# Attention and two feed-forward layers: where the softmax denominators are applied

### What does this kernel compute?

```python
scores = scale * np.matmul(q, k.transpose(0, 1, 3, 2))
keep = is_sink | in_window            # 4 sinks, and the last 128 keys
scores = np.where(keep, scores, -1000000000.0)
scores = scores - np.max(scores, axis=-1, keepdims=True)
a = np.exp(scores)
a = a / (np.sum(a, axis=-1, keepdims=True) + 1e-09)
attn = np.matmul(a, v)
...
h = x @ w_in                          # layer 1
y = (h * np.clip(h + 3.0, 0.0, 6.0) / 6.0) @ w_out
h = y @ w2_in                         # layer 2
out = (h * (1.0 / (1.0 + np.exp(-1.702 * h)))) @ w2_out
```

### Which lines change?

The widened inverses, their transposes and the side tiles go. GpSimd multiplies the probabilities in place by their inverse denominators, one multiplication a step, and TensorE transposes them after that. The product with the values then needs no scaling, and ScalarE copies it to x. The transposes come one group later (lag 4 in place of 2), as does the product with the values (6 in place of 4); the output gets a second PSUM bank. The loads of one unit (a pair of heads of one batch) are made in 6 issues in place of 11, the first two loads of the down weights stand behind all of them, and a warming loop at the start turns once in place of 3 times.

```diff
-    RAW_PARTS = [(i * QK // 4, (i + 1) * QK // 4) for i in range(4)]
-    RAW_LANDED, V_LANDED = 16 * len(RAW_PARTS), 16 * 7
+    RAW_PARTS = [(0, QK // 2), (QK // 2, QK)]
+    RAW_LANDED, V_LANDED = 16 * len(RAW_PARTS), 16 * 4
-    D_LAG, T_LAG, S_LAG, V_LAG, X_LAG = 2, 2, 4, 4, 6
+    D_LAG, T_LAG, V_LAG, X_LAG = 2, 4, 6, 6
...
         def out_at(k, h, lo, hi):
-            return psum[h * DH:(h + 1) * DH, 6, lo * HALF:hi * HALF]
+            return psum[h * DH:(h + 1) * DH, 6 + group_slot(k), lo * HALF:hi * HALF]
...
                 load_raw(n)
                 if n in (2, 3):
                     load_up(0, n - 2)
-                elif n in (4, 5):
-                    load_down(0, n - 4)
                 load_values(n)
+            for p in range(2):
+                load_down(0, p)
...
# GpSimd
-            def widen(it, k):
-                g = groups(it, k)
-                pool.wait_ge(inverted, g + 1)
...
+            def scale(it, k):
+                pool.wait_ge(inverted, groups(it, k) + 1)
+                pool.sem_inc(scale_begun, 1)
+                for j in range(2):
+                    tile = probs[:, ring(k + j), :, :]
+                    pool.tensor_tensor(tile, tile, denominator[:, group_slot(k), j, :].unsqueeze(2).to_broadcast([P, 2, WIDTH]),
+                                       ALU.mult).then_inc(scaled, 1)
...
-            unrolled([once_a_group(D_LAG, widen)], first_weights)
+            unrolled([once_a_group(D_LAG, scale)], first_weights)
...
# ScalarE
-            def sides_to_sbuf(it, k):
...
+            def outs_to_x(it, k):
+                act.wait_ge(out_ready, groups(it, k) + 1)
...
+                act.activation(flat[:, at:at + 2 * P], outs_at(k), ACT.Copy).then_inc(x_copied, 1)
...
-            unrolled([once_a_group(S_LAG, sides_to_sbuf), once_a_group(0, exps_of_step), once_a_group(T_LAG, transposed_to_sbuf),
-                      once_a_group(0, lambda it, k: exps_of_step(it, k + 1))], first_splits)
+            unrolled([once_a_group(0, exps_of_step), once_a_group(T_LAG, transposed_to_sbuf),
+                      once_a_group(0, lambda it, k: exps_of_step(it, k + 1)), once_a_group(X_LAG, outs_to_x)], first_splits)
...
# VectorE
-            def normalise(it, k):
...
-                dve.tensor_tensor(flat[:, at:at + 2 * P], outs_at(), sides[:, group_slot(k), :], ALU.mult).then_inc(x_copied, 1)
...
+            unrolled([once_a_group(0, lambda it, k: mask(0, it, k)), once_a_group(D_LAG, denominators),
+                      once_a_group(0, lambda it, k: mask(1, it, k)), once_a_group(D_LAG, invert),
+                      once_a_group(0, lambda it, k: mask(0, it, k + 1)), once_a_group(0, lambda it, k: mask(1, it, k + 1)),
                       once_a_group(T_LAG, lambda it, k: transposed_to_sbuf(it, k + 1))], first_splits)
...
# TensorE
-                        keep_warm((6, 3, 0)[i // 2])
+                        keep_warm((6, 1, 0)[i // 2])
...
+                pe.wait_ge(scaled, 2 * g + k % 2 + 1)
                 for h in range(2):
-                    pe.wait_ge(exps_ready, 2 * steps(it, k) + h + 1)
...
-            def side_transposes(it, k):
...
-                pe.wait_ge(sides_copied, g + 1)
-                if due(g):
-                    pe.wait_ge(x_copied, g)
+                if due(g - 1):
+                    pe.wait_ge(x_copied, g - 1)
...
-            looped(pe, [two_steps(0, scores), once_a_group(S_LAG, side_transposes), two_steps(T_LAG, transposes),
-                        once_a_group(V_LAG, values_product)])
+            looped(pe, [two_steps(0, scores), two_steps(T_LAG, transposes), once_a_group(V_LAG, values_product)])
...
+            for k in (-4, -3):
+                transposes(HEAD_PAIRS, k)
+            values_product(HEAD_PAIRS, -6)
+            pe.wait_ge(masked, 2 * ALL_STEPS)
+            up(0, 0, 0, (0, 3))
+            values_product(HEAD_PAIRS, -4)
             for k in (-2, -1):
                 transposes(HEAD_PAIRS, k)
-            values_product(HEAD_PAIRS, -4)
-            pe.wait_ge(masked, 2 * ALL_STEPS)
-            up(0, 0, 0, (0, 3))
-            side_transposes(HEAD_PAIRS, -2)
             up(0, 0, 0, (1,))
             values_product(HEAD_PAIRS, -2)
```

More of the change, by code:

```diff
@@ L196, in local_sink_attention_and_two_ffns @@
         probs_T = attn("probs_T", [P, 4 * 4 * P + 2 * P], F32)
-        inverse = attn("inverse", [P, 2, 2, P], F32)
-        sides = attn("sides", [P, 2, 2 * P], F32)
         neg_max = attn("neg_max", [P, PROBS_RING, 2], F32)
@@ L244, in out_at, with outs_at @@
         def out_at(k, h, lo, hi):
-            return psum[h * DH:(h + 1) * DH, 6, lo * HALF:hi * HALF]
[L247 to L251, removed]
+            return psum[h * DH:(h + 1) * DH, 6 + group_slot(k), lo * HALF:hi * HALF]
+        def outs_at(k):
+            return psum[:, 6 + group_slot(k), 0:2 * P]
         keys_loaded = [sem(f"keys_loaded{i}") for i in range(3)]
@@ L278, in local_sink_attention_and_two_ffns @@
         inverted = sem("inverted")
[L279 to L282, removed]
+        scaled = sem("scaled")
+        scale_begun = sem("scale_begun")
         scores_begun = sem("scores_begun")
@@ L418, in load_values @@
                 halves = v_halves[b, pair, :, :].rearrange("p (n d) -> p n d", n=2 * NB)
-                for lo in range(0, NB, NB // 2):
-                    part = slice(lo, lo + NB // 2)
-                    sp.dma_start(values[n % 2][:, part, :], blocks[:, part, :]).then_inc(v_loaded[n % 2], 16)
+                sp.dma_start(values[n % 2][:, :, :], blocks).then_inc(v_loaded[n % 2], 16)
                 sp.dma_start(half_values[n % 2][HALF:TAIL, :, :], halves[HALF:TAIL, :, :]).then_inc(v_loaded[n % 2], 16)
-                for lo in range(0, 2 * NB, NB // 2):
-                    part = slice(lo, lo + NB // 2)
+                for lo in (0, NB):
+                    part = slice(lo, lo + NB)
                     sp.dma_start(half_values[n % 2][0:HALF, part, :], halves[0:HALF, part, :]).then_inc(v_loaded[n % 2], 16)
@@ L566, in first_weights @@
                         up_low(n, part - 4)
-            unrolled([once_a_group(D_LAG, widen)], first_weights)
-            widen(HEAD_PAIRS, -2)
+            unrolled([once_a_group(D_LAG, scale)], first_weights)
+            scale(HEAD_PAIRS, -2)
             up_sums_first(2)
@@ L595, in transposed_to_sbuf @@
                 act.activation(probs_T_at(k), transposed_at(k), ACT.Copy).then_inc(T_copied[0], 1)
-            def sides_to_sbuf(it, k):
[L598 to L602, removed]
+            def outs_to_x(it, k):
+                act.wait_ge(out_ready, groups(it, k) + 1)
+                flat = x_all[:, :, :].rearrange("p j t -> p (j t)")
+                b, pair = unit(2 * (it + k // BODY) + PAIR(k))
+                at = pair * TOKENS + b * SEQ + BLOCK(k) * P
+                act.activation(flat[:, at:at + 2 * P], outs_at(k), ACT.Copy).then_inc(x_copied, 1)
             def round_first_x(*turns):
@@ L640, in exps_of_step @@
                     exps(it, k, h)
-            unrolled([once_a_group(S_LAG, sides_to_sbuf), once_a_group(0, exps_of_step), once_a_group(T_LAG, transposed_to_sbuf),
-                      once_a_group(0, lambda it, k: exps_of_step(it, k + 1))], first_splits)
-            sides_to_sbuf(HEAD_PAIRS, -4)
+            unrolled([once_a_group(0, exps_of_step), once_a_group(T_LAG, transposed_to_sbuf),
+                      once_a_group(0, lambda it, k: exps_of_step(it, k + 1)), once_a_group(X_LAG, outs_to_x)], first_splits)
+            transposed_to_sbuf(HEAD_PAIRS, -4)
+            outs_to_x(HEAD_PAIRS, -6)
+            outs_to_x(HEAD_PAIRS, -4)
             transposed_to_sbuf(HEAD_PAIRS, -2)
-            sides_to_sbuf(HEAD_PAIRS, -2)
+            outs_to_x(HEAD_PAIRS, -2)
             def empty(chunk):
@@ L773, in denominators @@
                 if due(g - 1):
-                    dve.wait_ge(widened, g - 1)
+                    dve.wait_ge(scaled, 2 * (g - 1))
                 dve.tensor_scalar(denominator[:, group_slot(k), :, :], total[:, ring(k):ring(k) + 2, :], 1e-9, None, op0=ALU.add,
@@ L847, in _ @@
                          (3, 9): (9, 10), (3, 11): (11,)}
[L848 to L851, removed]
+            unrolled([once_a_group(0, lambda it, k: mask(0, it, k)), once_a_group(D_LAG, denominators),
+                      once_a_group(0, lambda it, k: mask(1, it, k)), once_a_group(D_LAG, invert),
+                      once_a_group(0, lambda it, k: mask(0, it, k + 1)), once_a_group(0, lambda it, k: mask(1, it, k + 1)),
                       once_a_group(T_LAG, lambda it, k: transposed_to_sbuf(it, k + 1))], first_splits)
-            normalise(HEAD_PAIRS, -6)
             denominators(HEAD_PAIRS, -2)
             invert(HEAD_PAIRS, -2)
+            transposed_to_sbuf(HEAD_PAIRS, -3)
             transposed_to_sbuf(HEAD_PAIRS, -1)
-            normalise(HEAD_PAIRS, -4)
-            normalise(HEAD_PAIRS, -2)
             def empty(chunk):
@@ L982, in transposes @@
```

(13 more changed lines are left out.)

### Where does the old version spend its time?

The page is one execution under the profiler, slowest core; times in us unless marked ns, Lnnn a source line. Parts: engine busy times, 40 slices in busy tenths (PEclk is TensorE's granted clock), DMA queues, the critical chain, the costliest instruction groups (busy, mean ns, idle before and its releaser), DMA issues.

```text
span 594.2 us, 12672 instructions
## 1 busy us (share of the span) xinstructions
PE 586.7 (99%) x4825; PEld 528.2 (89%) x4825; DVE 406.3 (68%) x816; ACT 271.0 (46%) x599; POOL 163.4 (28%) x167
## 2 busy tenths in 40 slices
PE   9999999999999999999999999999999999999997
PEld 7888889989899898998989899898998989899896
DVE  7799977689985556764565986899655566645543
ACT  6789865646552323433134664465322134322322
POOL 1235335789600000000003788892000000000000
PEclk9999999999999999999999999999999999999999
DMA  8777672767964635445351587688548354465601
GB/s 230 224 196 207 183 299 80 306 235 272 407 243 138 230 128 192 180 146 225 124 216 66 197 297 285 215 323 316 191 140 302 126 211 162 157 214 194 233 15 71
DMA packets 23116, 121.47 MB, mean 204 GB/s; under 512 B 2816, under 2 KB 11264, under 8 KB 16928
## 3 DMA queue, kind: packets, MB, share of 16 engines
q1 hardware_dynamic: 22640, 120.52, 57.1%
q10 hardware_dynamic: 432, 0.39, 0.2%
HBM read 88.39 MB, written 32.51 MB: 203 GB/s over the span
## 4 chain that ended last, share of the span: by engine, by line
PE 88%; DVE 4%; issue 2%; ACT 2%; SPq 1%; POOL 1%; DMA 1%; DVEq 0%; ACTq 0%; POOLq 0%
PE psum L1042 12%; PE psum L1044 12%; PE psum L1043 12%; PE psum L1083 7%; PE psum L1082 7%; PE psum L1084 7%; PE psum L1077 6%; PE psum L1078 6%; PE psum L1079 6%; PE psum L963 2%; PE psum L1005 2%; PE psum L980 1%; PE psum L981 1%; DVE gated L903 1%; PE psum L990 1%
## 5 line engine op out<-in xcount | busy, mean ns | idle before, releaser
L1042 PE MATMUL psum<-x_split,up_split 128*128 128x256 f32 x672 | 190.6, 284 | 0.4 <-POOL up_split L540 0.4
L1044 PE MATMUL psum<-x_split,up_split 128*128 128x256 f32 x672 | 190.1, 283 | 0.0
L1043 PE MATMUL psum<-x_split,up_split 128*128 128x256 f32 x672 | 190.1, 283 | 0.0
L1042 PEld LDWEIGHTS psum<-x_split,up_split 128*128 128x128 f32 x672 | 128.8, 192 | 3.7 <-POOL up_split L540 1.7
L1043 PEld LDWEIGHTS psum<-x_split,up_split 128*128 128x128 f32 x672 | 128.8, 192 | 1.6
L1044 PEld LDWEIGHTS psum<-x_split,up_split 128*128 128x128 f32 x672 | 128.8, 192 | 0.0
L540 POOL TENSOR_TENSOR up_split<-up_raw,up_split 128x512 fp32r<-128x512 f32 (+1 forms) x32 | 38.2, 1211 | 185.5 <-ACT up_split L624 185.5
L885 DVE TENSOR_TENSOR hidden<-psum,hidden 128x512 f32<-128x512 f32 x48 | 32.9, 686 | 77.7 <-PE psum L1044 77.7
L683 ACT ACTIVATE gated<-hidden,one_half 128x512 f32<-128x512 f32 x48 | 32.4, 717 | 99.2 <-DVE hidden L896 99.2
L1077 PE MATMUL psum<-gated_split,down_split 128*128 128x512 f32 x192 | 75.0, 391 | 0.0
L1078 PE MATMUL psum<-gated_split,down_split 128*128 128x512 f32 x192 | 75.0, 391 | 0.0
(11 more groups left out here) (89 smaller groups left out, 1005.4 us busy)
## 6 DMA issues: line engine op xcount, KB each, us to landing
up_split<-kept_up SPq DMA_DIRECT2D x32, 1792.0 KB, 7.4
kept_up<-up_split SPq DMA_DIRECT2D x16, 1792.0 KB, 8.6
up_raw<-w SPq DMA_DIRECT2D x16, 512.0 KB, 4.6
down_raw<-w SPq DMA_DIRECT2D x16, 512.0 KB, 9.3
raw<-qk SPq DMA_DIRECT2D x28, 195.5 KB, 3.4
values<-v_keys SPq DMA_DIRECT2D x16, 192.0 KB
half_values<-v_halves SPq DMA_DIRECT2D x32, 96.0 KB
out<-y_stage SPq DMA_DIRECT2D x12, 256.0 KB, 8.6
```

The costliest lines, as they stand in the source:

```text
L1042: pe.matmul(product_at(q), w_high, x_high, start=d == 0, stop=False)
L1043: pe.matmul(product_at(q), w_high, x_low, start=False, stop=False)
L1044: last = pe.matmul(product_at(q), w_low, x_high, start=False, stop=d == 1)
```

### What were the times without the change?

| | |
|---|---|
| median of 3 runs | 595.17 us |
| the profiled execution, its own time | 596.08 us |
| its span | 594.2 us |
| TensorE (PE) busy | 586.7 us, 99% |
| VectorE (DVE) busy | 406.3 us, 68% |
| ScalarE (ACT) busy | 271.0 us, 46% |
| GpSimd (POOL) busy | 163.4 us, 28% |
| mean DMA rate | 204 GB/s |
| chain that ended last | PE 88%, DVE 4%, issue 2%, ACT 2%, SPq 1%, POOL 1%, DMA 1% |

### What was expected?

TensorE was taken to pace attention before the change, GpSimd 16 of the 24 groups after it. The terms +3.4 - 2.2 + 2 - 1 summed to +2.2 us, so 597.4 us, range 592 to 603.

### Faster or slower?

Change in run time: +1.1%.

With the change the kernel takes 601.85 us (median of 4 runs, 600.30 to 604.05), against 595.07 us before: a ratio of 1.0114, 95% interval 1.0092 to 1.0136, or 6.8 us slower. The profiled execution took 601.4 us, with a span of 599.4 us.

The account below looks back on a forecast made before the run.

Parts of the forecast that it names:

- TensorE's saving: Attention: two side transposes a group leave TensorE, 0.28 us a group, 6.7 us over 24 groups if TensorE stays the limit.
- the deeper lag: Start and end of attention: an estimated 1 us at the start and 1 us at the end, where the last scaling stands bare.
- +7.9 for GpSimd: Attention: at 3.35 us a group, 16 groups lose 3.4 us instead of winning; only the other 8 win, 2.2 us.
- -1 for the loads: Loads, later by one group but with fewer issues: left at -1 us.
- TensorE sets the pace in the middle of attention: Attention: TensorE is busy all of 50 to 60 us; one group of two query blocks takes 3.14 us.
- GpSimd needs 3.1 to 3.5 us a group in 16 groups: Attention groups with weight preparation: multiplications of 2.0 to 2.4 us plus 1.1 us, no less than the present 3.14 us.
- the forecast's 1.1 us for the weights: GpSimd's weight preparation in 16 of 24 groups: 9.72 us busy in 20 us, less about 2.5 us of widening, per group.
- the forecast mechanism: Attention: GpSimd's two multiplications a group lie on the path between the inverse and the transposes, so GpSimd sets the pace.
- The other side: Attention: GpSimd's multiplication costs well under 0.9 us, TensorE keeps the pace, 590.5 us; chance of faster 0.27.

### Why was the prediction right in its direction and too small?

The change made the kernel 6.8 us slower; 2.2 us slower was forecast, in a range of 592 to 603 us that held the 601.85 us measured. The main cause of the measured outcome is two costs that together outweigh what TensorE saved. The first is the multiplications on GpSimd: with the early loads put in a better order, the kernel took 598.15 us with them and 591.95 us when each was cut to 2 of 196 columns, 6.2 us less (5.5 us between executions at the full clock). The second is the changed loads, about 4.6 us: with the loads of the third unit (a unit is a pair of heads of one batch, counted from 0; its raw load brings queries and keys) held back and the raw load of unit 1 put first, the changed kernel stood 0.36% over the kernel before in place of 1.14%; and the changed loads alone, in the kernel before, took 600.04 against 595.37 us, 4.7 us more. With the loads in that order and the multiplications cut, the change gains 4.2 us (591.95 against 596.14 us). That 6.2 + 4.6 - 4.2 comes out near 6.8 us proves nothing, since the three are steps between the same kernels; what supports them is that each cost was met a second time, the loads in the kernel before (4.7 us) and the multiplications with the loads merely held back (4.8 us). Whether the better order of the loads would also help the kernel before was not tried, so a part of the 4.2 us may be its own.

Set out in the same way, the forecast was -6.7 us for TensorE's saving and +2 for the deeper lag, together -4.7 (measured -4.2); +7.9 for GpSimd, the 3.4 us that 16 groups were to lose and the 4.5 that they would else have won (measured +6.2); and -1 for the loads (measured +4.6). So the direction was right because the multiplications outweigh the saving, and the forecast was 4.4 us too low because of the loads. Luck has a part in both: the price of the multiplications was near although most of it arose in another way than forecast, and the range was wide enough for an error of 5.6 us in the loads.

Point by point:

- **TensorE sets the pace in the middle of attention, and the side transposes are worth 0.28 us a group (two query blocks).** Right. With the multiplications cut and the loads in order, the ten groups from the fourteenth to the last take 28.91 us, or 2.89 us each, against 32.19 us in the kernel before, where an undisturbed group takes 3.14 us and the late ones more.
- **The loads, "later by one group but with fewer issues, at -1".** This is the step that failed: a term that was given as a gain, with the fewer issues as its only reason, and that cost 4.6 us. It said nothing of what the same bytes do when they are issued together. In the changed kernel the loads of unit 1, the raw load of unit 2 and the first weights were all issued by 10.9 us, against 15.6 us before. TensorE then stood still from 16.5 to 19.2 us in front of an instruction whose data were ready, and was granted half its clock (1.2 of 2.4 GHz) from 18.45 to 25.27 us. The seventh group began 3.65 us late. That stop is not the only way to the loss: with the loads of unit 2 merely held back it was gone, but a wait of 1.9 us for a raw load and 3.4 us at half clock stood in its place, and the kernel took 599.67 us, 0.54% over the kernel before. The old loads in the changed kernel were no cure: 603.44 us, with 7.9 us of waits for raw loads in the trace of its slowest execution.
- **GpSimd needs 3.1 to 3.5 us a group in 16 groups and so sets a slower pace.** The price came out near (7.9 us forecast, 6.2 measured), but the mechanism was wrong for most groups. One multiplication took 0.88 us, not 0.98 to 1.2, so that with the forecast's 1.1 us for the weights GpSimd needs an estimated 2.9 us a group, less than the 3.14 us of before. With the loads in order, the full and the cut multiplication differ by only 0.6 us from the seventh group to the seventeenth (30.67 and 30.07 us). The loss comes behind that: 3.9 us from the seventeenth group to the last (24.10 and 20.25 us). The first two groups there are 0.8 us of it; TensorE's only recorded stops in them are short ones for GpSimd's probabilities, which is the forecast mechanism. The last four are 3.1 us of it. There VectorE splits x, and its ten subtractions of two SBUF operands took 10.7 us in place of 5.8: 0.41 us each with GpSimd silent, 1.03 us beside a multiplication and up to 1.50 us beside GpSimd's subtraction for the weights. So VectorE was late with the masks, and TensorE waited for it. The kernel before has this too in a smaller measure (7.3 us for the ten). The forecast priced GpSimd with VectorE beside it, but not VectorE with GpSimd beside it.
- **The deeper lag costs 1 us at the start and 1 us at the end.** Mis-sized at both ends. With the multiplications cut and the loads in order the seventh group began 1.15 us earlier than in the kernel before, so no cost at the start shows there, though the order of the loads may hide one. At the end, from the scores of the last group to the first down product, it is 17.58 us in the kernel before, 18.84 us with the loads in order and the multiplications cut, and 19.75 us in the changed kernel; some 0.95 us more is lost behind that, in the next three pairs of weights, in both kernels with the deeper lag and not in the kernel before with the changed loads alone. So the end costs 2.2 us with the deeper lag, and 0.9 us more with the multiplications.
- **The other side, 590.5 us if GpSimd's multiplication were cheap.** This needed cheap multiplications and harmless loads. With each cut to 2 columns and the loads in order the kernel took 591.95 us, 4.2 us under the kernel before in the same session, where the forecast's sum was 4.7 us under.

The Trainium skill, "SBUF — State Buffer", section "Who interferes with whom", says that VectorE contends with GpSimd's reads when both of its inputs lie in SBUF, and, outside its modes with two ports, not with one SBUF input. The traces agree: the subtractions went from 0.41 us alone to 1.03 us beside a multiplication, while the mask operation, which takes one input from PSUM, took 351 ns on the mean with the full and with the cut multiplication in the two kernels with the loads of unit 2 held back.

What stays open: why TensorE's instructions came late, if it was they. One 16 KB block on an instruction queue moved from 16.6 us on, in that very stop and at the end of the crowd of loads, and in the traces of all eight kernels the twelve stops of TensorE of over 0.3 us with no reason shown end 1.2 to 1.5 us after such a block has been moved. The Trainium skill, "Runtime: NRT & Kernel Launch", section "Instruction fetch mechanics", has instructions arrive in 16 KiB blocks over a DMA queue and calls the cost of crossing a block mostly hidden; the stop of 2.73 us, if it is that, was not. No trace shows when a block was asked for, and no run moved the code alone, so that the crowd of loads as the reason why it came late is argued and not shown; with the loads in order stops of 1.4 and 1.2 us of this kind remained.

### What carries over to other kernels?

When loads are merged into fewer issues, ask what they now queue in front of, and look at the first 20 us of the trace for stops and for the granted clock: a short stop at the start can be paid a second time at half clock. Work given to an idle GpSimd is not free because GpSimd has the time for it: look for VectorE instructions with two SBUF operands in the same stretch, and price those too. TensorE's saving reached the end here as 4.2 us, the deeper lag taken off, but only with the two neighbours quiet.

### What did the runs show of the hardware that was not expected?

- A GpSimd multiplication of 128x392 with a broadcast operand took 0.84 us where VectorE ran no instruction with two SBUF inputs beside it, 0.88 us on the mean and at most 1.29 us. VectorE's subtraction of 128x256 went from 0.41 us alone to 1.03 us beside it, and to 1.50 us beside a GpSimd subtraction of 128x512; in the group shown it ended 0.3 us behind GpSimd's instruction.
- About 2 us into a stop TensorE's granted clock fell to half (1.2 GHz) and stayed there for 6.8 us, during 6 of which TensorE was at work again (kernel after, from 18.45 us). Not every stop brought this: in the kernel before with the changed loads the clock fell at the end of a stop of 2.0 us and not at one of 2.5 us. Executions of one and the same kernel differed in it too: 596.8 to 598.3 us at a mean granted clock of 0.999 to 1.0, and 598.3 to 600.4 us at 0.997.
- TensorE stood still for 2 to 2.7 us without any wait that the profile can name, only in kernels whose loads were issued in 6 large parts a unit; the kernel before, with 11 smaller ones, showed 0.4 us. All twelve stops of this kind over 0.3 us, in eight traces, ended 1.2 to 1.5 us after a 16 KB block on an instruction queue had been moved.
